# Transposes of a linear-attention kernel issued per half of the rows, into two PSUM banks

**Profile.** The page is one execution under the profiler, slowest core; times in us unless marked ns, Lnnn a source line. Parts: engine busy times, 40 slices in busy tenths (PEclk is TensorE's granted clock), DMA queues, the critical chain, the costliest instruction groups (busy, mean ns, idle before and its releaser), DMA issues.

```text
span 1038.9 us, 32125 instructions
## 1 busy us (share of the span) xinstructions
PE 1000.0 (96%) x13312; PEld 843.7 (81%) x13312; DVE 633.5 (61%) x1005; ACT 414.5 (40%) x788; POOL 460.9 (44%) x1531
## 2 busy tenths in 40 slices
PE   5998989999899999999999999999999999999998
PEld 5776767778798888898888888888898888887797
DVE  6877356777776666666567567467567565442343
ACT  3443434455443344443344443344434344332332
POOL 4777764527437336346346346255355255100000
PEclk8988989999999999999999999999999999999999
DMA  9963566667886774757665757765658744555552
GB/s 173 181 145 77 159 138 191 171 169 210 227 227 192 162 167 128 185 149 185 153 159 136 188 138 204 153 141 153 168 145 204 166 116 128 170 179 174 169 165 76
DMA packets 267407, 169.33 MB, mean 163 GB/s; under 512 B 199680, under 2 KB 229376, under 8 KB 267264
## 3 DMA queue, kind: packets, MB, share of 16 engines
q1 hardware_dynamic: 267264, 167.29, 63.7%
HBM read 141.03 MB, written 26.21 MB: 161 GB/s over the span
## 4 chain that ended last, share of the span: by engine, by line
PE 79%; DVE 4%; ACT 2%; issue 1%; ACTq 0%; DVEq 0%
PE aside L862 32%; PE moe_bank L949 17%; PE moe_bank L934 8%; PE both L761 3%; PE both L826 2%; PE both L836 2%; PE both L723 2%; PE both L840 2%; PE both L753 2%; PE both L804 2%; PE both L736 1%; PE both L812 1%; PE both L786 1%; PE both L849 1%; PE both L706 1%
## 5 line engine op out<-in xcount | busy, mean ns | idle before, releaser
L665 POOL TENSOR_TENSOR inv_tmp<-blk,inv 128x60 f32<-128x60 f32 (+24 forms) x744 | 210.1, 282 | 369.4 <-DVE blk L1460 312.5
L669 POOL TENSOR_TENSOR inv<-inv,inv_tmp 128x60 f32<-128x60 f32 (+24 forms) x744 | 235.4, 316 | 58.3
L949 PE MATMUL moe_bank<-v_ring,h_hi 128*128 128x320 f32 x768 | 175.7, 316 | 0.0
L862 PE MATMUL aside<-xT_hi,w_ring 128*128 128x512 f32 x480 | 150.2, 410 | 2.2 <-DVE h_lo L1528 1.5
L862 PE MATMUL aside<-x2T_hi,w_ring 128*128 128x512 f32 x480 | 148.1, 405 | 4.2 <-DVE h_lo L1528 4.1
L1538 DVE SCALAR_TENSOR_TENSOR aside<-aside,left 128x512 f32<-128x512 f32 x96 | 66.9, 696 | 122.1 <-ACT left L1247 122.1
L949 PEld LDWEIGHTS moe_bank<-v_ring,h_hi 128*128 128x128 f32 x768 | 127.8, 188 | 5.4
L1528 DVE TENSOR_TENSOR h_lo<-aside,h_hi 128x512 fp32r<-128x512 f32 x144 | 97.4, 676 | 51.1 <-ACT h_hi L1239 50.2
L1239 ACT CAST h_hi<-aside 128x512 fp32r<-128x512 f32 x144 | 84.6, 588 | 95.0 <-DVE aside L1538 49.8
L949 PE MATMUL moe_bank<-v_ring,h_lo 128*128 128x320 f32 x384 | 118.6, 309 | 0.0
L1247 ACT ACTIVATE left<-aside 128x512 f32<-128x512 f32 x96 | 57.4, 598 | 116.4 <-PE aside L862 116.3
(11 more groups left out here) (147 smaller groups left out, 1495.7 us busy)
## 6 DMA issues: line engine op xcount, KB each, us to landing
w_ring<-gate_rows SPq DMA_DIRECT2D x40, 640.0 KB, 4.7
w_ring<-win_rows SPq DMA_DIRECT2D x40, 640.0 KB, 4.0
v_ring<-wout_rows SPq DMA_DIRECT2D x80, 320.0 KB, 3.0
v_ring<-fold_rows SPq DMA_DIRECT2D x48, 320.0 KB, 4.2
gate_rows<-w_ring SPq DMA_DIRECT2D x8, 640.0 KB, 5.9
win_rows<-w_ring SPq DMA_DIRECT2D x8, 640.0 KB, 3.8
wout_rows<-v_ring SPq DMA_DIRECT2D x16, 320.0 KB, 5.5
stage<-in_moe_w SPq DMA_DIRECT2D x8, 512.0 KB
```

Of the source, the lines that this page charges most:

```text
L665: nc.gpsimd.tensor_tensor(tmp, x[:, j, 0:j].unsqueeze(2).broadcast_to([P, j, X - lo]), mine[:, j:j + 1, lo:X].broadcast_to([P, j, X - lo]) ...
L669: nc.gpsimd.tensor_tensor(mine[:, 0:j, lo:X], mine[:, 0:j, lo:X], tmp, ALU.add).then_inc(solve, 1)
L862: last = nc.tensor.matmul(bank(use), w, x, start=n == 0, stop=n == len(terms) - 1)
L949: last = nc.tensor.matmul(bank(f"o{s}")[:, 0:M], h[at % RING][:, s * P:(s + 1) * P], weights[:, rest * M:(rest + 1) * M], start=f == 0 and ...
```

**Old kernel.**

| what | value |
|---|---|
| measured time, median of 3 | 1039.91 us |
| the profiled execution's own time, and its span | 1040.6 us, 1038.9 us |
| mean granted TensorE clock (share of full speed) | 0.985 |
| busy share: TensorE matmul, weight load, VectorE, ScalarE, GpSimd | 96%, 81%, 61%, 40%, 44% |
| share of TensorE in the chain of work that ended last | 79% |
| from the start of eight full turns (502.45 us) to the next matmul | 0.79 us |
| from the start of cross (505.25 us) to the next matmul | 1.10 us |

**Reference program.**

```python
# r, k, v, w, a, b: [4, 8, 768, 40]
for t in range(S):
    y[:, :, t] = einsum('bhd,bhde->bhe', rt, state)
    Sa = einsum('bhde,bhe->bhd', state, at)
    state = state * wt[:, :, None, :] - einsum('bhd,bhe->bhde', Sa, bt) + einsum('bhd,bhe->bhde', vt, kt)
x = y.transpose(0, 2, 1, 3).reshape(3072, 320)
x = ((x @ w1) * (x @ w2)) @ w3 @ w_out          # d_ff 1024
out = maximum(x @ w_in, 0) ** 2 @ w_out2        # d_ff 2048
```

**Modification.** The turns of a|r, b|k and u|v, eight transposes of 128 rows each, become sixteen of 64 rows: rows 0 to 63 of a pair go to the first bank, rows 64 to 127 to the second, and the copies and scalings that read them follow this layout. The turn of the scaled b|k back to rows takes each head by itself (40 partitions, both steps' halves) into its bank. w is loaded on 128 partitions (one batch on each half) and turned by four full transposes instead of eight of 64 rows. VectorE and ScalarE now read different banks after the turn of a|r, and two waits of one on the other are gone there, and one in mask_ak. The matmuls of cross and make_read only have a helper renamed, `of_head` to `of_half`; those two hunks are left out.

```diff
@@ -23,7 +23,7 @@
             return ctx.enter_context(nc.semaphore(name))
 
         P, X, C = 128, self.PAIRS, self.C
-        self.w_raw = sb("w_raw", [P, X, 2, DP])
+        self.w_raw = sb("w_raw", [P, X // 2, 2, DP])
         self.ar_raw = sb("ar_raw", [P, X, 2, DP])
         self.bk_raw = sb("bk_raw", [P, X, 2, DP])
         self.uv = [sb(f"uv{h}", [P, X, 2, DP]) for h in range(2)]
@@ -50,9 +50,9 @@
         return self.tokens(x, n).rearrange("b (g q) t e -> q t (b g) e", q=2)[q]
 
     def w_loads(self, n):
-        D = self.w.shape[3]
-        out = self.w_raw[0:self.C].rearrange("t x q e -> t (x q) e")[:, :, 0:D]
-        return [(self.loaded_w, out, self.rows(self.w, n))]
+        D, C = self.w.shape[3], self.C
+        return [(self.loaded_w, self.w_raw[C * b:C * (b + 1)].rearrange("t x q e -> t (x q) e")[:, :, 0:D],
+                 self.tokens(self.w, n)[b].rearrange("h t e -> t h e")) for b in range(2)]
 
     def ar_loads(self, n):
         D, C = self.w.shape[3], self.C
@@ -227,10 +227,7 @@
 
             return its_first(n) if n <= OPENING else its_second(n)
 
-        def by_pair(n, rows=slice(0, P)):
-            return its_both(n)[rows].rearrange("s (x q t) -> s x q t", x=X, q=2)
-
-        def of_head(n, q, rows=slice(0, P)):
+        def of_half(n, q, rows=slice(0, P)):
 
             return (its_first, its_second)[q](n)[rows].rearrange("s (x t) -> s x t", x=X)
 
@@ -678,7 +675,7 @@
                 return t[rows, x].rearrange("t q e -> t (q e)")[:, 0:E]
 
             def turn_w(n):
-                pe.wait_ge(loaded_w, 16 * (n + 1))
+                pe.wait_ge(loaded_w, 32 * (n + 1))
                 if n <= OPENING:
                     wait(pe, rows_copied, n - 1)
                 elif n == OPENING + 1:
@@ -686,9 +683,8 @@
                     pe.wait_ge(blocks_copied, 2 * n)
                 else:
                     pe.wait_ge(rows_copied, n)
-                for x in range(X):
-                    last = nc.tensor.transpose(its_second(n)[0:E, x * C:(x + 1) * C], pair(w_raw, x, slice(0, C)),
-                                               ident[0:C, 0:C])
+                for x in range(X // 2):
+                    last = nc.tensor.transpose(its_second(n)[0:E, x * P:(x + 1) * P], pair(w_raw, x), ident[:])
                 last.then_inc(turned_w, 1)
 
             def turn_ar(n):
@@ -703,7 +699,9 @@
                     if n == OPENING + 1:
                         pe.wait_ge(x_copied, n)
                 for x in range(X):
-                    last = nc.tensor.transpose(its_both(n)[0:E, x * P:(x + 1) * P], pair(ar_raw, x), ident[:])
+                    for z in range(2):
+                        last = nc.tensor.transpose(of_half(n, z, slice(0, E))[:, x], pair(ar_raw, x, half_rows(z)),
+                                                   ident[half_rows(z), half_rows(z)])
                 last.then_inc(turned_ar, 1)
 
             def turn_bk(n):
@@ -711,7 +709,9 @@
                 pe.wait_ge(scaled_a, 2 * (n + 1))
                 pe.wait_ge(r_apart, 2 * (n + 1))
                 for x in range(X):
-                    last = nc.tensor.transpose(its_both(n)[0:E, x * P:(x + 1) * P], pair(bk_raw, x), ident[:])
+                    for z in range(2):
+                        last = nc.tensor.transpose(of_half(n, z, slice(0, E))[:, x], pair(bk_raw, x, half_rows(z)),
+                                                   ident[half_rows(z), half_rows(z)])
                 last.then_inc(turned_bk, 1)
 
             def cross(n):
@@ -733,8 +733,10 @@
                 else:
                     pe.wait_ge(u0_copied, n)
                 for x in range(X):
-                    last = nc.tensor.transpose(its_both(n)[:, x * P:x * P + E], bkT[n % 2][0:E, x].rearrange("e z s -> e (z s)"),
-                                               ident[0:E, 0:E])
+                    for q in range(2):
+                        rows = half_rows(q, D)
+                        last = nc.tensor.transpose(of_half(n, q)[:, x, 0:D], bkT[n % 2][rows, x].rearrange("e z s -> e (z s)"),
+                                                   ident[rows, rows])
                 last.then_inc(turned_rows, 1)
 
             def make_z(n):
@@ -801,7 +803,9 @@
                 elif OPENING <= n and n + 2 < WINDOWS:
                     pe.wait_ge(decayed, n + 3)
                 for x in range(X):
-                    last = nc.tensor.transpose(its_both(n)[0:E, x * P:(x + 1) * P], pair(uv[half], x), ident[:])
+                    for z in range(2):
+                        last = nc.tensor.transpose(of_half(n, z, slice(0, E))[:, x], pair(uv[half], x, half_rows(z)),
+                                                   ident[half_rows(z), half_rows(z)])
                 last.then_inc(turned_uv, 1)
 
             def add_state(n):
@@ -1162,25 +1166,25 @@
                     act.wait_ge(cleared, n + 1)
                 else:
                     act.wait_ge(y_made, n - 3 if n < OPENING + 2 else n - 1)
-                for step, q in enumerate((1, 0)):
-                    wait(act, scaled_a, (2 * n + 1) * step)
-                    nc.scalar.copy(rbd_of(n)[kept(q), :, q, :], by_pair(n, kept(q))[:, :, 1, :]).then_inc(r_apart, 1)
+                for q in (1, 0):
+                    nc.scalar.copy(rbd_of(n)[kept(q), :, q, :], of_half(n, 1, kept(q))).then_inc(r_apart, 1)
 
             def copy_blocks(n):
                 act.wait_ge(crossed, n + 1)
                 wait(act, lanes_filled, n)
                 for at in range(2):
                     rows = slice(BLK * at, BLK * (at + 1))
-                    nc.scalar.copy(diag[rows], of_head(n, 0, rows)[:, :, BLK * at:BLK * (at + 1)])
+                    nc.scalar.copy(diag[rows], of_half(n, 0, rows)[:, :, BLK * at:BLK * (at + 1)])
                 for q in range(2):
                     lo = DP * q
                     wait(act, masked_ak, (2 * n + 1) * q)
-                    nc.scalar.copy(n10[n % 4][lo:lo + BLK], of_head(n, q, slice(lo, lo + BLK))[:, :, BLK:C]).then_inc(
+                    nc.scalar.copy(n10[n % 4][lo:lo + BLK], of_half(n, q, slice(lo, lo + BLK))[:, :, BLK:C]).then_inc(
                         blocks_copied, 1)
 
             def copy_rows(n):
                 act.wait_ge(turned_rows, n + 1)
-                nc.scalar.copy(bk_row[n % 2][:], by_pair(n)[:, :, :, 0:D]).then_inc(rows_copied, 1)
+                nc.scalar.copy(bk_row[n % 2][:].rearrange("s x q e -> s q x e"),
+                               its_both(n).rearrange("s (q x t) -> s q x t", q=2, x=X)[:, :, :, 0:D]).then_inc(rows_copied, 1)
 
             def copy_x(n):
                 act.wait_ge(z_made, n + 1)
@@ -1195,7 +1199,8 @@
 
             def copy_uvT(n):
                 act.wait_ge(turned_uv, n + 1)
-                nc.scalar.copy(uvT[0:E], its_both(n)[0:E].rearrange("e (x s) -> e x s", x=X)).then_inc(uvT_copied, 1)
+                nc.scalar.copy(uvT[0:E].rearrange("e x (z s) -> e z x s", z=2),
+                               its_both(n)[0:E].rearrange("e (z x s) -> e z x s", z=2, x=X)).then_inc(uvT_copied, 1)
 
             def place_state(n):
                 act.wait_ge(state_new, n + 1)
@@ -1411,8 +1416,9 @@
         def _(dve):
             def scan(n):
                 dve.wait_ge(turned_w, n + 1)
+                w_turned = its_second(n)[0:E].rearrange("e (x b t) -> e b x t", x=X // 2, b=2)
                 for x in range(X):
-                    last = nc.vector.tensor_tensor_scan(decay[n % 4][0:E, x, 1:C + 1], its_second(n)[0:E, x * C:(x + 1) * C],
+                    last = nc.vector.tensor_tensor_scan(decay[n % 4][0:E, x, 1:C + 1], w_turned[:, x // 4, x % 4],
                                                         zeros[0:E].broadcast_to([E, C]), 1.0, ALU.mult, ALU.add)
                 last.then_inc(decayed, 1)
 
@@ -1428,27 +1434,26 @@
                 wait(dve, z_made, n - 1)
                 for q in range(2):
                     rows = kept(q)
-                    wait(dve, r_apart, (2 * n + 1) * q)
-                    nc.vector.scalar_tensor_tensor(out=azk[n % 2][rows, :, q, :], in0=by_pair(n, rows)[:, :, 0, :],
+                    nc.vector.scalar_tensor_tensor(out=azk[n % 2][rows, :, q, :], in0=of_half(n, 0, rows),
                                                    scalar=-1.0, in1=decay[n % 4][rows, :, 0:C],
                                                    op0=ALU.mult, op1=ALU.mult).then_inc(scaled_a, 1)
 
             def scale_bk(n):
                 dve.wait_ge(turned_bk, n + 1)
                 dve.wait_ge(undecayed, 2 * (n + 1))
-                nc.vector.tensor_tensor(bkT[n % 2][0:E], by_pair(n, slice(0, E)),
-                                        undecay[0:E].unsqueeze(2).broadcast_to([E, X, 2, C]),
+                nc.vector.tensor_tensor(bkT[n % 2][0:E].rearrange("e x z s -> e z x s"),
+                                        its_both(n)[0:E].rearrange("e (z x s) -> e z x s", z=2, x=X),
```

(10 more changed lines are left out.)

**Effect.** The kernel needs nearly the same time, 0.28% less.

The changed kernel takes 1037.01 us (median of 22 runs, 1033.05 to 1041.17) beside 1040.01 us for the kernel before (22 runs): a ratio of 0.9972, 95% interval [0.9959, 0.9986]. That is 3 us faster, where 12 us were forecast; the time lies inside the stated range.

What follows compares the result with a forecast made beforehand. The prediction took TensorE to bound the kernel. Its terms summed to 0.4 to 0.75 us a window, times 20 windows 8 to 15 us, taken as 11; it forecast 1028 us, range 1012 to 1041.

Steps and rivals of the forecast that it cites:

- the bottleneck: From 500 to 700 us TensorE, busy 199.53 of 200.00 us, bounds the kernel; VectorE and ScalarE have slack.
- The saving per window: All edited groups in one window of attention together: 0.4 to 0.75 us less TensorE time.
- the count of 20 windows: From about 140 to 940 us, 20 of 24 windows run between the experts' matmuls; TensorE time saved comes off the end.
- The turns of a|r, b|k and u|v: Three turns per window: 16 narrow transposes at about 0.68 us; 0.1 to 0.15 us saved each, 0.3 to 0.45 together.
- way to the other side: Narrow turns: weight loads of two row tiles do not overlap, windows lose some 0.7 us, about 1054 us; slower chance 0.14.
- The rows turn: Turn of b|k back to rows, 40 columns instead of 104 but twice the weight loads: 0.1 us won to 0.1 lost.
- w: Turn of w, from 8 narrow to 4 full transposes: about 0.2 us less a window.

**Why the prediction was wrong in size.**

**The direction and the bottleneck were right.** The forecast was 1028 us; the kernel takes 1037.01, 3 us faster than before. (The sum behind the forecast gave 11 us; 1028 is 12 below the 1040 of the kernel before.) TensorE is busy 198.44 of 200 us in the steady part, and its stream did get shorter in every steady window, by the edited groups.

**Two steps failed, each by about half.** The saving per window, put at 0.4 to 0.75 us with 0.55 in the middle, measured 0.32; and the count of 20 windows that bring it, of which 20 times 0.32 would still be 6.4 us, left 3.0.

**The main cause of the small gain** is that leaving the full array for a part of it and coming back takes two thirds of what the narrow transposes save. Eight transposes of 128 columns occupied TensorE for 0.79 us before the next matmul. With each turn issued twice, sixteen further narrow ones cost 0.44 us, a saving of 0.35; but a group of narrow ones starts 0.31 instead of 0.23 us after the last full matmul, and the next full one starts only 0.07 us before the group's last end, where it is 0.24 behind a group of full ones, so that from full matmul to full matmul it takes 0.90 instead of 1.02 us. The saving that arrives is 0.12 us. This fits what the Trainium skill says in "TensorEngine Tiling (Array Packing)", section Tiling Modes, that changing the tiling mode drains the engine; the 0.31 against 0.23 us is this trace's size of the way in.

**The turns of a|r, b|k and u|v were sized nearly rightly.** The forecast had 0.68 us for sixteen and 0.1 to 0.15 us saved; the trace has 0.66 and 0.12. The forecast's own terms give 1.02 less 0.31 + 0.68 - 0.06, or 0.09 us, a little less than it took. Its way to the other side, that the weight loads of the two row tiles do not overlap, is refuted: they start 3 to 6 ns apart, and a pair of narrow transposes follows the pair before after 56 ns, where full ones follow each other after 109.

**The rows turn was mis-sized.** This is the turn of the scaled b|k back to rows. It was put at anything from 0.1 us won to 0.1 lost, so at nothing in the middle. It loses: with it undone a window is 0.085 us shorter, and with it alone added to the kernel before a window is 0.08 us longer (39.51 against 39.42, rounded) and the kernel takes 1043.03 us, ratio 1.0026 [1.0011, 1.0040]. The group's own span did fall, from 0.88 to 0.69 us. But before, it was a full-array group whose ends overlapped its neighbours; from full matmul to full matmul it went from 0.88 to 0.94 us, and the experts' matmuls behind it start more slowly (the first four take 1.04 us to the next group's start, before 1.01). And 40 columns buy nothing over 64: the group of 40 spans 0.69 us, that of 64 spans 0.66.

**w was a little over-sized:** 0.2 us forecast. From full matmul to the start of the 32-row tiled group behind it, 0.90 us became 0.76, so 0.14.

**A wait took part of it.** Three times 0.11 to 0.12, plus 0.14, less 0.09, is 0.38 to 0.41 us a window, about the forecast's lower end of 0.4. Measured are 0.32. Part of the rest is that the second full matmul behind a tiled group is 0.02 us later still; part are waits. Once every four windows TensorE waits for h_lo, a low part that VectorE makes for the experts, right behind the turns of a|r and b|k; that wait grew from 0.47 to 0.74 us, since TensorE came earlier and VectorE did not, and a new one of 0.11 us stands behind a turn of u|v. Counted to the second full matmul behind each group, waits included, the means of twelve windows are 0.09 us saved for a|r, 0.08 for b|k, 0.07 for u|v, 0.14 for w, and 0.085 lost for the rows: 0.30 of the 0.32. The longer wait in the timelines of TensorE, before and after:

```profile
543.51 1.17 PE L862 MATMUL aside<-x2T_hi,w_ring 128*128 128x512 f32 x4 [0.47 <-DVE h_lo L1528]
```

```profile
540.03 1.16 PE L866 MATMUL aside<-x2T_hi,w_ring 128*128 128x512 f32 x4 [0.74 <-DVE h_lo L1533]
```

**The other step that failed was the factor: "TensorE time saved per window comes off the end", for 20 windows.** The profile behind it showed 500 to 700 us; the windows from 140 us on were taken to be alike. It holds from window 8 on: from there to the end 708.10 us became 703.75, 4.35 us less. The first 330 us are not paced by TensorE throughout: in them it is idle for 30.9 us before and 32.0 after. Two profiles of the same changed kernel reach window 8 at 328.95 and 333.37 us and then agree to 0.02 us. In the later one TensorE stands for 4.01 us behind a ScalarE that waits for a weight from DMA, and then runs at half clock for some microseconds. When the weight lands decides more here than what TensorE saved: the kernel with the new turns in the opening only has the steady program of the kernel before, comes to window 6 at 249.93 us instead of 248.51 and to window 7 at 290.07 instead of 291.54, because this wait of ScalarE is 1.91 us instead of 4.79. The measured 3.0 us is less than the 4.35 us of the part after it, so, if that part repeats in all runs, the first third on average gave nothing and took back about 1 us; the interval of the ratio, 1.5 to 4.3 us of gain, puts that between nothing and 3 us. That savings ahead of such a wait are waited out would fit, but no run shows it.

**What stays open** is why that first third answers as it does. With the new turns only in it the kernel takes 1038.08 us, with the new turns only after it 1036.32, with both 1037.01; by the ratios that is 2.4, 3.3 and 2.9 us of gain, and the surplus of the two parts over the whole is about as large as its uncertainty. With the rows turn whole everywhere the kernel takes 1031.55 us, some 5 us less than the changed kernel, while its profile shows only 1.15 us of that after window 8; with the rows whole in the first five windows alone it takes 1036.09. That points to windows 5 to 8, where the wait for the weight lies, but the faster kernel has six runs only. One correlate: the mean granted clock was 0.9866 to 0.9875 in the runs of the kernel before and 0.9868 with all rows turns whole, but 0.9825 to 0.9851 in the five kernels that have the narrow rows in some or all windows and ran ten times or more. 0.004 of 1037 us is 4 us of clock, enough for the difference. But the kernel with the new turns in the opening only is among the five with 0.9848 and is yet faster than before. Nor do runs of one kernel agree on the sign: the five fastest of 22 runs of the changed kernel (mean 1033.5 us) have 0.988 and the five slowest (1039.5) 0.979, while of 22 runs of the kernel before the five fastest (1037.5) have 0.987 and the five slowest (1042.1) 0.990. No run separates the clock from the waits that precede its falls.

**What to carry to other kernels.**

Count a tiled group of TensorE from the last full matmul before it to the first full one behind it, or the second, not by its own span: the span of the rows turn fell by 0.19 us while the kernel lost 0.08 us a window. In this kernel the narrow form was cheap inside a group (0.44 us for 16 more transposes) and dear at its ends: alone between full matmuls, the group of eight wide transposes went only from 1.02 to 0.90 us. Multiply a gain per window only by the windows that a profile shows to be paced by that engine; a periodic landmark in two profiles of the same kernel shows which these are.

**What the runs showed that was not expected.**

- The steady part repeats to a tenth of a microsecond: 703.75, 703.73, 703.65 and 703.65 us from window 8 to the end in four profiles with the same steady program. The runs of the changed kernel lie 8 us apart, and the 4.4 us between its two profiles lie before window 8. So one profile resolves 0.1 us in the steady part, where 22 runs of the whole leave an interval of 2.8 us.
- The time of a transpose goes with the columns that move through, until it does not. From one to the next in a group it is 109 ns for 128 columns, 88 to 89 for 104, and 55 to 56 for 64 in a single row tile, which is about 0.85 ns a column; in two row tiles a pair of 64 columns takes those 56 ns too. By that measure a pair of 40 columns would take 34 ns, an estimate from these steps, but it takes 62 to 64: the group of 40 columns spans 0.69 us, that of 64 columns 0.66. The 40-column ones also have 128 instead of 104 weight columns; whether these wider weights set their pace was not tried.
